# Expert slots of a fused attention and mixture-of-experts kernel: both sets of transposes in one stretch inside the output products, and the rows rounded behind three weight pieces

### Which function is being tuned?

```python
def _moe2_ref(x, w_gate, w_output_gate, w1, w2):
    logits = x @ w_gate
    e_idx = np.argmax(logits, axis=1)
    ...
    for e in range(E):                       # 8 experts, D = 512, F = 1024
        mask = e_idx == e
        h = np.maximum(x[mask] @ w1[e], 0.0)
        ye = h @ w2[e]
        out[mask] = gate_w[mask, None] * eom[mask, e, None] * ye
```

### What does the change do?

TensorE's output products (eight blocks of three matmuls) are cut: five blocks, then the four transposes of the next rows and the eight of the hidden values in one stretch, then the last three blocks, which signal y_made. ScalarE rounds the next rows (hi_xg) after three of the four pieces of w2 instead of ahead of all of them. VectorE makes the rows' low part (lo_xg) after two pieces of w2 instead of ahead of them. In slot 0, which has no output products, the table of weights comes ahead of the transposes of the rows.

```diff
-            def outputs(s, par):
-                pe.wait_ge(y_weighted, START + s)
-                for f in range(NE):
+            def outputs(s, par, blocks=range(NE)):
+                if blocks[0] == 0:
+                    pe.wait_ge(y_weighted, START + s)
+                for f in blocks:
...
-                mm.then_inc(y_made, 1)
+                if blocks[-1] == NE - 1:
+                    mm.then_inc(y_made, 1)
 
             def expert_slot(s, par, first=False, last=False):
 
                 hidden(s, par, first)
-                if not last:
-                    turn_xg(s + 1, 1 - par)
                 if first:
                     weight_table()
                 else:
-                    outputs(s - 1, 1 - par)
+                    outputs(s - 1, 1 - par, range(0, NE - 3))
+                if not last:
+                    turn_xg(s + 1, 1 - par)
                 turn_hidden(s)
+                if not first:
+                    outputs(s - 1, 1 - par, range(NE - 3, NE))
...
-            def hi_w2(s, par, first=False):
+            def hi_w2(s, par, chunks, first=False):
...
-                for c in range(CD):
+                for c in chunks:
...
                 relu_hidden(s, 1)
+                hi_w2(s, par, range(0, CD - 1), first)
                 if not last:
                     hi_xg(s + 1)
-                hi_w2(s, par, first)
+                hi_w2(s, par, (CD - 1,), first)
                 if not first:
                     weight_outputs(s - 1)
                 hi_hidden(s, 0)
...
-            def lo_w2(s, par):
-
-                for c in range(CD - 1):
+            def lo_w2(s, par, chunks):
+
+                for c in chunks:
...
             def expert_slot(s, par, first=False, last=False):
                 if not last:
                     lo_w1(s + 1, 1 - par)
-                    lo_xg(s + 1)
                 if first:
                     slot_weight_table()
-                lo_w2(s, par)
+                lo_w2(s, par, range(0, CD - 2))
+                if not last:
+                    lo_xg(s + 1)
+                lo_w2(s, par, (CD - 2,))
                 lo_hidden(s, 0)
                 lo_hidden(s, 1)
```

### What does the profiler show before the change?

One profiled execution on the slowest core, in us unless ns is written; L12 is line 12 of the kernel. 1 busy time (PEld: TensorE's weight loads), 2 busy tenths in 40 slices (PEclk: granted clock), 3 DMA queues, 4 the chain that ended last, 5 costly groups with the idle time before them and its releaser, 6 DMA issues.

```text
span 810.1 us, 16560 instructions
## 1 busy us (share of the span) xinstructions
PE 782.2 (97%) x5061; PEld 676.6 (84%) x5061; DVE 657.5 (81%) x1090; ACT 590.3 (73%) x1046; POOL 349.2 (43%) x321
## 2 busy tenths in 40 slices
PE   8999999999999999999999999987999999999995
PEld 6888888888888888999999999977888888888884
DVE  5777777777775999987787877756999999999972
ACT  5666766766766888866776676642899898988873
POOL 5366466465453322222222222212357765575452
PEclk9999999999999999999999999997999999999998
DMA  5667677776654320100000010055781113416930
GB/s 129 139 149 168 152 179 163 159 175 161 145 127 119 97 79 14 40 1 1 13 26 0 0 39 0 0 178 193 248 291 51 42 49 135 150 45 232 361 126 1
DMA packets 75236, 88.64 MB, mean 109 GB/s; under 512 B 34355, under 2 KB 51459, under 8 KB 75204
## 3 DMA queue, kind: packets, MB, share of 16 engines
q1 hardware_dynamic: 72004, 80.11, 35.8%
q0 software_dynamic: 3040, 8.13, 3.0%
q10 hardware_dynamic: 160, 0.00, 0.0%
HBM read 108.82 MB, written 8.18 MB: 144 GB/s over the span
## 4 chain that ended last, share of the span: by engine, by line
PE 92%; DVE 3%; issue 1%; ACT 1%; DMA 1%; POOL 1%; DVEq 0%; POOLq 0%; SPq 0%
PE ps_s L585 17%; PE ps_t L756 13%; PE ps_s L733 13%; PE ps_t L603 10%; PE ps_o L512 9%; PE ps_t L498 8%; PE ps_o L603 5%; PE ps_s L483 4%; PE ps_s L485 4%; PE ps_s L742 2%; PE ps_p L461 2%; PE ps_s L547 2%; PE ps_p L468 1%; DVE mask_st L1020 1%; PE ps_o L720 1%
## 5 line engine op out<-in xcount | busy, mean ns | idle before, releaser
L1455 POOL TENSOR_TENSOR g_lo<-num_b,g_hi 128x384 fp32r<-128x384 f32 x64 | 65.5, 1024 | 207.9 <-ACT g_hi L879 120.4
L585 PE MATMUL ps_s<-xT,win_hi 128*128 (+1 forms) x512 | 132.7, 340 | 0.0
L1025 DVE TENSOR_REDUCE row_max<-ps_s 128x1 f32<-128x768 f32 x96 | 91.0, 948 | 44.9 <-PE ps_s L485 44.8
L1287 DVE TENSOR_TENSOR w_lo<-w_raw,w_hi 128x1024 fp32r<-128x1024 f32 x76 | 124.8, 1700 | 2.4 <-ACT w_hi L936 0.8
L800 ACT ACTIVATE probs<-ps_s,exp_bias,exp_scale 128x768 f32<-128x768 f32 x96 | 95.5, 995 | 9.1 <-DVE exp_bias L1037 8.9
L585 PEld LDWEIGHTS ps_s<-xT,win_hi 128*128 128x128 f32 x512 | 92.4, 188 | 3.7 <-issue 0.3
L806 ACT ACTIVATE probsT<-ps_t 128x384 f32<-128x384 f32 x96 | 47.4, 494 | 60.2 <-PE ps_t L498 60.2
L585 PE MATMUL ps_s<-xT,win_lo 128*128 (+1 forms) x256 | 86.2, 337 | 0.0
L498 PE MATMUL ps_t<-ident,probs 128*128 128x128 f32 x576 | 80.3, 276 | 0.9 <-DVE probsT L1051 0.9
L936 ACT ACTIVATE w_hi<-w_raw 128x1024 fp32r<-128x1024 f32 x76 | 76.7, 1063 | 2.1 <-DMA w_raw<-in_moe_w_dram 2.1
L512 PE MATMUL ps_o<-probsT,v_raw 128*64 128x128 f32 x1152 | 76.3, 277 | 1.9 <-DVE probsT L1051 1.9
(11 more groups left out here) (208 smaller groups left out, 1983.4 us busy)
## 6 DMA issues: line engine op xcount, KB each, us to landing
w_raw<-in_moe_w_dram SPq DMA_DIRECT2D x152, 512.0 KB
xT<-x_st SPq DMA_DIRECT2D x32, 192.0 KB, 3.6
scale_row<-row_inverse_scratch SPq DMA_DIRECT2D x32, 191.8 KB, 3.7
win_raw<-in_moe_w_in_dram SPq DMA_DIRECT2D x16, 256.0 KB, 3.8
x_sb<-in_moe_w_out_dram SPq DMA_DIRECT2D x16, 256.0 KB, 2.7
qk_raw<-in_q_dram SPq DMA_DIRECT2D x16, 192.0 KB, 3.2
qk_raw<-in_k_dram SPq DMA_DIRECT2D x16, 192.0 KB, 3.7
v_raw<-in_v_dram SPq DMA_DIRECT2D x16, 192.0 KB, 3.2
```

The costliest lines, as they stand in the source:

```text
L585: mm = pe.matmul(h_bank[f % 4], a[w], xT[:, c, blocks, l, :], start=(c == 0 and n == 0), stop=(c == CD - 1 and n == 2))
L1025: dve.tensor_reduce(row_max[:, c:c + 1], ps_s[c % 2][:, :, 0:HALF], AX.XY, ALU.max).then_inc(maxed, 1)
L1287: dve.tensor_tensor(w1_lo[par][:, c, :], w1_raw[:, c, :], w1_hi[par][:, c, :].bitcast(F32), ALU.subtract).then_inc(w1_lo_made, 1)
```

### What were the times without the change?

| what | value |
|---|---|
| time, median of 3 (lowest to highest) | 812.96 us (810.26 to 813.94) |
| the profiled execution, its own time | 812.01 us |
| its span | 810.1 us |
| granted TensorE clock, mean | 0.989 |
| busy: PE, DVE, ACT, POOL | 97%, 81%, 73%, 43% |
| chain that ended last: PE, DVE, ACT | 92%, 3%, 1% |
| of it, hidden products L733, output products L756 | 13%, 13% |

### What did the forecast say?

The prediction took gapless TensorE, 12.25 us a slot, as the bound before, and a 12.5 us loop through VectorE after; 2.7 (slot 0) + 4.2 (loop) + 0.9 (end) = 7.8 us, giving 820.8 us, range 815.5 to 824.5.

### What happened to the run time?

Change in run time: +1.4%.

The changed kernel takes 823.87 us (median of 6, 821.29 to 827.19) beside 812.73 us for the kernel before (median of 6): ratio 1.014, 95% interval 1.0121 to 1.0159. It is slower by 11.1 us. The two profiled executions differ by 822.2 - 810.1 = 12.1 us of span. In all that follows the numbers of the trace are of such single executions.

The account below looks back on a forecast made before the run.

Parts of the forecast that it names:

- A join of transposes saves nothing: TensorE, expert stage: transposes cost strictly by number, four 0.44 us and eight 0.87, so joining two stretches saves nothing.
- The loop: Expert slots: weighting, VectorE's low parts, then next hidden products form a loop of 12.5 us, 0.26 above TensorE's 12.25.
- first leg: From the start of ScalarE's weighting to VectorE's first low part: 2.65 us.
- The loop's price: Over 16 slots, the loop's 0.26 us above 12.25 costs 4.2 us, as a TensorE wait for xgT_lo.
- Slot 0: Rounding of the rows stands behind three pieces of w2, hidden by nothing: about 2.7 us.
- The end: Last eight transposes stand ahead of the weighting, so the last wait for hT_lo starts 0.87 us later.
- The way to the other side: VectorE's contention with GpSimd shrinks 0.3 us a slot, loop fits 12.25, slot 0 loses under 2: 815 us; within half a per cent 0.13.

### Why was the prediction right, and which term it had too small?

**The main cause.** The change closed a loop through VectorE that is longer than TensorE's work for a slot. Output products end, ScalarE weights them, GpSimd issues the scatter and makes its low part, VectorE makes four first-layer low parts, two second-layer ones and the rows' low part, and only then can the next hidden products start. In the changed kernel this takes 12.43 us from the weighting's start, 12.57 with the hand-overs at both ends, where TensorE needs 12.25 us for a slot. The output products now end right at the start of the next hidden ones, 0.87 us later than they did. Slots 2 to 17 took 201.77 us instead of 196.06: 5.7 of the 12.1 us between the two traces. The rest is at the two ends, 2.4 us each, and in the slot behind the first, 1.7: two new long waits of TensorE, with a lower clock behind them. The loop was shown from three sides. With TensorE's old order back the kernel took 818.1 us instead of 823.9, with VectorE's rows back ahead 819.9, and with GpSimd's low part moved ahead of its scatter 817.3. In each of the three the slots from the third on were 12.25 us again, but for one of 14.17 us in the first, behind a late gather, and three of up to 12.89 in the second. These fall where the DMA engines were busy for 75 to 89% of the time; that this is their cause isn't shown.

**A join of transposes saves nothing: right.** Four and eight transposes take 0.44 and 0.87 us in one stretch as they did in two.

**The loop: right in its kind and nearly in its length, wrong in its first leg.** The forecast had a loop of 12.5 us: ScalarE's weighting and rounding, 2.65 us, then 6.83 us of first-layer low parts on VectorE, then two second-layer pieces and the rows' low part. The trace shows 12.57. GpSimd's low part starts at just the same time as VectorE's, 2.65 us behind the weighting, so the trace of before couldn't tell the two legs apart by that sum. The run with half of the hidden values rounded ahead of the weighting could: VectorE started 0.5 us sooner and ended no sooner, 9.57 us behind the weighting's start as ever. What counts is that VectorE's four instructions end 4.50 us after GpSimd's one, so that VectorE gets nothing done in its 2.4 us. With GpSimd's one moved ahead of its scatter they ended 4.49 us after it, and so sooner, 7.93 us behind the weighting's start. In a stretch of the kernel before in which GpSimd only issued gathers, the same four took 4.62 us:

```profile
556.89 4.62 DVE L1287 TENSOR_TENSOR w_lo<-w_raw,w_hi 128x1024 fp32r<-128x1024 f32 x4
```

The Trainium skill, "SBUF — State Buffer", section "SBUF: two separate sides", tells of a pair of ports that VectorE, with two SBUF inputs, and GpSimd hold in turn for a whole instruction. The traces agree on the standing time, 6.92 us instead of 4.6. The section also says that the one that starts first gets the pair; by the records the traces don't agree with that: with half of the hidden values rounded earlier, VectorE's record began 0.49 us ahead of GpSimd's, and still VectorE was the one that lost.

**The loop's price: 4.2 us forecast, 5.7 measured.** The forecast took the excess of the loop over 12.25 us, 0.26, in each of 16 slots. The traces show 0.36 a slot, but not so spread: the loop runs over two slots, once through TensorE and once through the other engines, and TensorE waits in every second slot. The eight waits are 3.2 us together. The other 2.5 come with the waits, 0.31 us a time: the overlap of TensorE's products that a wait breaks, and a slightly longer group behind it. This part wasn't in the sum; that the total came near is in part luck.

**Slot 0: 2.7 us forecast, 2.8 measured, and 1.7 more behind it.** The rounding of the rows stands behind three second-layer pieces there, and TensorE waits 3.10 us for them instead of 0.29. (The slot itself is 2.45 us longer, as its own products happened to take 0.38 less.) VectorE's two pieces ahead of the rows' low part end in the same moment, but with the low part put back ahead of them the wait was still 3.11 us: ScalarE's rounding is enough. The forecast counted the wait and not what follows: slot 1's hidden products took 7.4 us instead of 5.7. With slot 0 alone as before the change the kernel took 819.9 us, 4.0 less, the wait and the slow products together; there slot 1's products took 5.7 us.

**The end: 0.87 us forecast, 2.4 measured.** The last wait grew from 1.16 to 2.04 us, as forecast, by the eight transposes that now stand ahead of the weighting. But the last 24 products took 7.3 us instead of 5.7.

**The step that was missed is the clock.** Behind the waits of 3.1 and 2.0 us the granted clock was 0.73 and 0.66 in windows of 5 us, that is, partly at the lower of TensorE's two levels, 1.2 and 2.4 GHz. With products that nobody reads put into the two waits it was 1.00, and the products behind took 5.5 us; that kernel took 823.4 us all the same, as the fill was longer than the waits. Behind waits of 0.29 us in slot 0 (two traces) and of 1.16 us at the end (two traces) the 24 products took 5.7 us. In the profiled execution the lower clock is 1.65 + 1.6 = 3.3 us of the 12.1. The Trainium skill, "TensorE: Matmul & The Clock Gate", section "Part 1: The HAM clock gate", says that an idle array falls to half its clock; by that rule, the traces agree, with products 0.43 us apart instead of 0.23. The term of the sum that was mis-sized is therefore what a wait costs TensorE: the wait itself was about right each time, what comes behind was left out. The sum was 7.8 us, the medians differ by 11.1. The measured 823.9 us lies close under the upper end of the range, 824.5, and two of its six executions lie above it: the range held by its width, and not because it allowed for the clock.

**The way to the other side.** The forecast named a smaller contention with GpSimd as the way to 815 us. The change didn't bring it: VectorE's four first-layer low parts still took 6.92 us. Another order of GpSimd's list did, its low part ahead of its scatter: 5.29 us, no stalls, 817.3 us.

### What carries over to other kernels?

Before a result is moved to the end of a slot, follow who waits for it through all engines, also through one that passes nothing on and only holds another up; if the chain back to the slot's own start is longer than the busiest engine's work, it sets the period. When two candidates for a leg are equal in the trace, the leg isn't known until one of them is shortened. Price a new TensorE wait with what comes with it: here 0.3 us of broken overlap, and in most executions some 1.6 us of lower clock where it was 2 to 3 us long.

### What did the runs show of the hardware that was not expected?

- VectorE's 128x1024 subtraction of two SBUF operands (1.2 us) makes no progress while GpSimd's of the same shape runs (2.4 us): in five kernels four of them end 4.5 us after it. GpSimd's one-column copies go the other way: beside VectorE they took 1.18 us, alone 0.17, and they cost VectorE nothing (four subtractions in 4.50 us beside three such copies).
- The lower clock behind a wait of the same length isn't in every execution. Behind 3.1 us in slot 0, the 24 products took 7.37, 7.35, 7.35 and 8.61 us in four traces and 5.75 in a fifth. Behind 2.04 us at the end they took 7.34, 7.36 and 7.34 in three and 5.74 in a fourth. So a single profile gives each of these terms only to some 1.6 us, and once, with 8.61 us, to 2.9.
